# Three convolution taps of the first tile on TensorE, first weight residuals in two parts, one exchange ahead of a load, and the last two output sums reordered

## The edit

Taps 0 to 2 of tile 0's main channels become three matmuls with diagonal matrices that ScalarE builds from the identity; VectorE does taps 3 to 6 and adds the sum from PSUM. The first three weight pieces are rounded and subtracted in columns 0 to 255 and 256 to 767 apart. Tile 1 is rounded one hidden tile earlier, and its exchanges are issued one weight piece earlier. For the last two hidden tiles of the whole run the products for the rest channels come first, and the store of the last tile is in two parts.

```diff
@@ TensorE
+            def first_taps():
+                pe.wait_ge(xT_copied, 2)
+                pe.wait_ge(halo_ready, 1)
+                for k in range(PE_TAPS):                      # PE_TAPS = 3
+                    pe.wait_ge(tap_square, k + 1)
+                    mm = pe.matmul(hp[:, 2, :].rearrange("p (b s) -> p b s", b=B), diagonals[:, k, :], xT[:, 0:B, k:k + P],
+                                   start=k == 0, stop=k == PE_TAPS - 1)
+                mm.then_inc(conv_part, 1)
             turn_x(0)
+            first_taps()
             turn_x(1)
@@ first_tiles
-                    pe.wait_ge(*low_of(part))
+                    pe.wait_ge(w1_lo, part + 1)
@@ in1
-                if prev is None and t == T1 // 2:
-                    pe.wait_ge(*low_of(SECOND_HALF))
+                if prev is None and t in (2, T1 // 2):
+                    pe.wait_ge(*low_of(2 if t == 2 else SECOND_HALF))
@@ end
+            def last_out2():
+                for t in (T2 - 2, T2 - 1):
+                    pe.wait_ge(lo2_done, T2 * (NB - 1) + t + 1)
+                    mm = outward_rest(wo2, column_of(t), t % RING, False, t == T2 - 1)
+                mm.then_inc(rest_summed, 1)
+                for t in (T2 - 2, T2 - 1):
+                    outward_main(wo2, column_of(t), t % RING, False, t == T2 - 1).then_inc(out2_done, 1)
-            rest_ = trailing((2, NB - 1))
-            some_of(rest_)
-            some_of(rest_)
+            some_of(trailing((2, NB - 1)))
+            last_out2()
             turn_last(NB - 1)
@@ ScalarE
             xT_copy(0)
+            for k in range(PE_TAPS):
+                act.activation(diagonals[:, k, :], ident[:], ACT.Copy, scale=taps[:, 0, k:k + 1]).then_inc(tap_square, 1)
             piece_hi(0)
@@ z_copy, last tile
+                    act.wait_ge(rest_summed, 1)
+                    act.copy(acc_up[:, 1, :], acc[:, 3, :]).then_inc(z_copied, 1)
+                    act.wait_ge(out2_done, T2 * NB)
+                    act.copy(acc_up[:, 0, :], acc[:, 2, :]).then_inc(z_copied, 1)
@@ gated, first tile
-                    if t == 10 and prev is None:
+                    if t == 9 and prev is None:
                         x0_round(j + 1)
@@ VectorE
-                for k in range(K):
-                    tap(0, 0, k, K + k)
-                    if k == 0:
-                        x0_rest_low(0, 1)
-                piece_lo(0)
+                main = y0[:, 0:B, :]
+                dve.tensor_scalar(main, xT[:, 0:B, PE_TAPS:PE_TAPS + P], taps[:, 0, PE_TAPS:PE_TAPS + 1], None, ALU.mult) \
+                   .then_inc(conv_step, PE_TAPS)
+                x0_rest_low(0, 1)
+                for k in range(PE_TAPS + 1, K):
+                    tap(0, 0, k, K + k - 1)
+                dve.wait_ge(conv_part, 1)
+                dve.wait_ge(conv_step, TAPS - 1)
+                dve.tensor_tensor(main, main, hp[:, 2, :].rearrange("p (b s) -> p b s", b=B), ALU.add) \
+                   .then_inc(conv_step, 1)
+                for n in range(2):
+                    first_lo(n, 0)
                 x0_low(0, 2)
...
-                        if t == 10:
+                        if t == 9:
                             x0_low(j + 1)
                             x0_rest_low(j + 1)
...
             keep_halo(0)
-            for n in range(1, FIRST):
-                piece_lo(n)
+            first_lo(2, 0)
+            for n in range(3):
+                first_lo(n, 1)
+            piece_lo(3)
@@ SyncE
-            for n in range(FIRST, PIECES1 + 7):
+            for n in range(FIRST, PIECES1 + 6):
                 load_piece(n)
             swap_x0(1)
             spread_x0(1)
-            for n in range(PIECES1 + 7, len(pieces)):
+            for n in range(PIECES1 + 6, len(pieces)):
                 load_piece(n)
+            def store_last(j):
+                to = out_v[j * P:(j + 1) * P, :, :]
+                sp.wait_ge(o_last, 1)
+                sp.dma_start(to[:, :, P:D], o_sb[:, :, P:D]).then_inc(o_room, 16)
+                sp.wait_ge(turn_copied, 2)
+                sp.wait_ge(o_last, 2)
+                sp.dma_start(to[:, :, 0:P], o_sb[:, :, 0:P]).then_inc(o_room, 16)
```

More of the change, by code:

```diff
@@ L35, in conv_gated_squared_mlp @@
     TAPS = 2 * K
+    PE_TAPS = 3
     EARLY = 1
@@ L83, in conv_gated_squared_mlp @@
         ident = sb("ident", [P, P])
+        diagonals = hid_t[:, 0, 0:PE_TAPS * P].rearrange("p (k c) -> p k c", c=P)
         o_sb = stage[:, 0, 0:B * D].rearrange("p (b d) -> p b d", b=B)
@@ L150, in conv_gated_squared_mlp @@
         taps_ready = sem("taps_ready")
+        conv_part = sem("conv_part")
+        rest_summed = sem("rest_summed")
         x_turned = sem("x_turned")
@@ L165, in conv_gated_squared_mlp @@
         xT_copied = sem("xT_copied")
+        tap_square = sem("tap_square")
         halo_ready = sem("halo_ready")
@@ L181, in conv_gated_squared_mlp, with inward1 @@
         o_last = sem("o_last")
-        def inward1(k, c0, n):
+        def inward1(k, c0, n, cuts=()):
+            bounds = [0, *cuts, n]
             return ([(w_gate[LOWER[k], c0:c0 + n], 0, R), (w_val[UPPER[k], c0:c0 + n], R, P)], n,
-                    [(0, n, w1[:, 2 * k, c0:c0 + n], w1[:, 2 * k + 1, c0:c0 + n])])
+                    [(a, b, w1[:, 2 * k, c0 + a:c0 + b], w1[:, 2 * k + 1, c0 + a:c0 + b])
+                     for a, b in zip(bounds, bounds[1:])])
         def inward2(k, c0, n):
@@ L205, in out_piece @@
             return ([(tiles, 0, P)], None, places)
-        pieces = [inward1(k, 0, CHUNK) for k in FIRST_SLICES] + [out_piece(w_out1, wo1, 0)]
+        pieces = [inward1(k, 0, CHUNK, (2 * P,)) for k in FIRST_SLICES] + [out_piece(w_out1, wo1, 0)]
         FIRST = len(pieces)
@@ L228, in low_of @@
             if n < PIECES1:
-                return w1_lo, split_upto[n]
+                return w1_lo, split_upto[max(n, 2)]
             return w2_lo, split_upto[n] - split_upto[PIECES1 - 1]
@@ L317, in store @@
             def store(j):
[L318 to L322, removed]
-                sp.dma_start(out_v[bass.ds(j * P, P), :, :], o_sb).then_inc(o_room, 16)
+                sp.wait_ge(o_turned, O_SQUARES * (j + 1))
+                sp.dma_start(out_v[bass.ds(j * P, P), :, :], o_sb).then_inc(o_room, 16)
+            def store_last(j):
[5 more added lines that the diff above has]
+                sp.dma_start(to[:, :, 0:P], o_sb[:, :, 0:P]).then_inc(o_room, 16)
             sp.sem_inc(o_room, 16)
@@ L365, in _ @@
             store(NB - 2)
-            store(NB - 1)
-            sp.wait_ge(o_room, 16 * (NB + 1))
+            store_last(NB - 1)
+            sp.wait_ge(o_room, 16 * (NB + 2))
         @block.gpsimd
@@ L478, in in2, with outward_main, outward_rest @@
                 up.then_inc(hid_ready, 1)
-            def outward(wo, col, slot, first, last, main_room, rest_room):
+            def outward_main(wo, col, slot, first, last):
                 h, l = hi[:, slot, :], lo[:, slot, :]
-                hi_w, lo_w, rest_w = wo[:, col, 0:P], wo[:, col, P:2 * P], wo[:, col, 2 * P:2 * D]
-                if first and main_room:
-                    pe.wait_ge(*main_room)
+                hi_w, lo_w = wo[:, col, 0:P], wo[:, col, P:2 * P]
                 for w, v, s, e in ((hi_w, h, first, False), (lo_w, h, False, False), (hi_w, l, False, last)):
                     pe.matmul(acc[:, 0, :], w[lower], v[lower], start=s, stop=e)
[L488 to L491, removed]
+                    mm = pe.matmul(acc[:, 2, :], w[upper], v[upper], start=s, stop=e)
+                return mm
+            def outward_rest(wo, col, slot, first, last):
+                rest_w = wo[:, col, 2 * P:2 * D]
+                for v, s, e in ((hi[:, slot, :], first, False), (lo[:, slot, :], False, last)):
                     pe.matmul(acc[:, 1, :], rest_w[lower], v[lower], start=s, stop=e)
@@ L494, in outward @@
                 return mm
+            def outward(wo, col, slot, first, last, main_room, rest_room):
+                if first and main_room:
+                    pe.wait_ge(*main_room)
+                outward_main(wo, col, slot, first, last)
+                if first and rest_room:
+                    pe.wait_ge(*rest_room)
+                return outward_rest(wo, col, slot, first, last)
             def room(prev):
@@ L697, in z_copy @@
             def z_copy(j):
-                act.wait_ge(out2_done, T2 * (j + 1))
-                for n in (1, 0) if isinstance(j, int) and j == NB - 1 else (0, 1):
-                    act.copy(acc_up[:, n, :], acc[:, 2 + n, :]).then_inc(z_copied, 1)
+                if isinstance(j, int) and j == NB - 1:
+                    act.wait_ge(rest_summed, 1)
+                    act.copy(acc_up[:, 1, :], acc[:, 3, :]).then_inc(z_copied, 1)
+                    act.wait_ge(out2_done, T2 * NB)
+                    act.copy(acc_up[:, 0, :], acc[:, 2, :]).then_inc(z_copied, 1)
+                else:
+                    act.wait_ge(out2_done, T2 * (j + 1))
```

(10 more changed lines are left out.)

## The computation

```python
# x: (4, 4096, 192)  weight: (8 heads, 7 taps)
w = softmax(weight, axis=-1)
x = causal depthwise convolution of x over the sequence, 7 taps, 24 channels to a head   # (16384, 192)
x = (sigmoid(x @ w_gate) * (x @ w_val)) @ w_out1      # hidden 1536
x = (relu(x @ w_in2) ** 2) @ w_out2                   # hidden 2048
```

## Where the time went without the edit

| | before |
|---|---|
| median of 3 runs | 2351.21 us |
| the profiled execution | 2351.51 us |
| its span | 2349.8 us |
| TensorE busy | 2329.1 us, 99% |
| VectorE busy | 1886.9 us, 80% |
| ScalarE busy | 1274.5 us, 54% |
| share of TensorE in the chain that ended last | 99% |

### Its profile

How to read it: one execution, slowest core, us unless ns; L and a number is a source line. 1 busy time by engine, 2 the same in 40 slices (tenths; PEclk the granted TensorE clock), 3 DMA queues, 4 the chain that set the end, 5 groups by cost and what they waited for, 6 DMA issues and landing times.

```text
span 2349.8 us, 54270 instructions
## 1 busy us (share of the span) xinstructions
PE 2329.1 (99%) x20512; PEld 1993.3 (85%) x20512; DVE 1886.9 (80%) x3968; ACT 1274.5 (54%) x2338; POOL 149.0 (6%) x121
## 2 busy tenths in 40 slices
PE   7999999999999999999999999999999999999999
PEld 6888888888888888888888888888888888888888
DVE  7778788787787887887878878788787787887856
ACT  4545555455554455545555545555555555455555
POOL 1200000000000000000000000000000000000000
PEclk9999999999999999999999999999999999999999
DMA  6111111111111111101111111111111110111101
GB/s 159 39 39 42 36 47 41 33 47 29 47 46 28 47 29 49 47 25 47 31 47 47 29 45 40 36 47 42 31 47 29 47 49 25 47 29 49 41 22 34
DMA packets 93167, 99.28 MB, mean 42 GB/s; under 512 B 8208, under 2 KB 77328, under 8 KB 93136
## 3 DMA queue, kind: packets, MB, share of 16 engines
q1 hardware_dynamic: 92880, 98.27, 16.7%
q10 hardware_dynamic: 256, 0.59, 0.1%
HBM read 19.27 MB, written 12.58 MB: 14 GB/s over the span
## 4 chain that ended last, share of the span: by engine, by line
PE 99%; DVE 0%; DMA 0%; issue 0%; ACT 0%; SPq 0%; DVEq 0%; ACTq 0%
PE hp L439 52%; PE acc L488 24%; PE acc L493 16%; PE hp L438 4%; PE acc L487 2%; PE acc L492 1%; DVE y L847 0%; DMA xin<-in_x_dram 0%; DVE w L787 0%; DVE hid_t L799 0%; PE acc L533 0%; DVE xs L820 0%; ACT act_t L651 0%; SPq L276 0%; DVE y_rest L824 0%
## 5 line engine op out<-in xcount | busy, mean ns | idle before, releaser
L438 PE MATMUL hp<-xs,w 64*128 64x512 f32 x5760 | 1399.6, 387 | 5.4 <-DVE xs L820 3.8
L439 PE MATMUL hp<-xs,w 64*128 64x512 f32 x5760 | 1399.7, 387 | 0.0
L439 PEld LDWEIGHTS hp<-xs,w 64*128 64x128 f32 x5760 | 1061.3, 184 | 182.2
L438 PEld LDWEIGHTS hp<-xs,w 64*128 64x128 f32 x5760 | 1061.3, 184 | 12.7 <-DVE xs L820 4.2
L813 DVE TENSOR_TENSOR lo<-hid_t,hi 128x512 fp32r<-128x512 f32 x896 | 613.9, 688 | 63.8 <-ACT hi L621 59.8
L651 ACT ACTIVATE act_t<-hp 128x512 f32<-128x512 f32 x384 | 230.2, 599 | 697.9 <-PE hp L438 697.9
L487 PE MATMUL acc<-hi,wo 64*128 64x512 f32 x1792 | 549.0, 386 | 0.0
L488 PE MATMUL acc<-hi,wo 64*128 64x512 f32 x1792 | 549.0, 386 | 0.0
L654 ACT ACTIVATE act_t<-hp 128x512 f32<-128x512 f32 x512 | 302.6, 597 | 186.4 <-PE hp L438 183.3
L799 DVE TENSOR_TENSOR hid_t<-hp,act_t 128x512 f32<-128x512 f32 x384 | 265.1, 690 | 158.7 <-ACT act_t L651 150.3
L488 PEld LDWEIGHTS acc<-hi,wo 64*128 64x128 f32 x1792 | 329.8, 184 | 57.0
(11 more groups left out here) (75 smaller groups left out, 2132.1 us busy)
## 6 DMA issues: line engine op xcount, KB each, us to landing
xs<-xs SPq DMA_DIRECT2D x160, 256.0 KB, 3.7
xs<-y_rest SPq DMA_DIRECT2D x128, 128.0 KB, 3.1
out_dram<-stage SPq DMA_DIRECT2D x32, 384.0 KB, 2.6
xin<-in_x_dram SPq DMA_DIRECT2D x30, 384.0 KB, 3.2
moved<-y_parts SPq DMA_DIRECT2D x32, 128.0 KB, 2.2
moved<-z_parts SPq DMA_DIRECT2D x31, 128.0 KB, 2.2
stage<-in_moe_w_out_dram SPq DMA_DIRECT2D x7, 384.0 KB, 3.9
stage<-in_moe_w_in_dram SPq DMA_DIRECT2D x12, 128.0 KB, 2.9
```

Source lines behind the costliest of these rows:

```text
L438: low = pe.matmul(hp[:, 2 * pair, :], w[lower, wk, c], xs[lower, xk, :], start=s, stop=e)
L439: up = pe.matmul(hp[:, 2 * pair + 1, :], w[upper, wk, c], xs[upper, xk, :], start=s, stop=e)
```

## Timing with the edit

The edit hardly moved the run time (-0.19%).

| | before | after |
|---|---|---|
| median of 17 runs | 2351.20 us (2350.50 to 2351.96) | 2346.70 us (2346.51 to 2347.04) |
| ratio, 95% interval | | 0.9981 (0.9974 to 0.9988) |
| the profiled execution's span | 2349.8 us | 2344.9 us |
| TensorE busy | 2329.1 us | 2331.7 us |

The change takes 4.5 us off (2351.20 − 2346.70), 0.19%. The forecast was 3.5 us and 2347.7 us, with 2346.0 to 2349.2 as its range.

The account below looks back on a forecast made before the run. TensorE is busy 99% of the span and the loop's code is unchanged, so only start, tile 1's idle stretch and tail can give time: 1.6 + 0.9 + 1.0 = 3.5 us less, 2347.7 us, range 2346.0 to 2349.2.

Parts of the forecast that it names:

- Three places, the loop untouched: TensorE's span: only what precedes its first matmul, the idle stretch where tile 1 begins and the tail can give time.
- VectorE's chain, 1.7 us less: Before TensorE's start: three taps (0.78 us each) leave VectorE, an addition of about 0.7 comes; about 1.7 us less.
- Tap matmuls of 1.7 us, three in 5.1, done at 13.5: TensorE before its first product: three tap matmuls run from about 8.4 to 13.5 us, just in time for 13.7.
- The rival in which they cost twice that: At the start: tap matmuls end near 18.6 us, TensorE starts 3.1 us later than before, total 2352.4 us.
- The start at its faster level, but capped by the swap and a weight piece, 1.6 us in all: TensorE's start: near 15.9 us, perhaps at its faster level; swap and weight piece cap the gain at 1.6 (0.9 to 2.6).
- The input load ahead of the swap: At the start: the swap stands behind a later input load, part of what caps the gain at 1.6 us.
- Tile 1, 0.9 us: Where tile 1 begins: TensorE's 0.89 us idle goes, as the spread comes 3 us earlier; gain 0.9 us.
- The end, 1.0 us: After the last matmul: main addition 0.6 us sooner, one copy less before the store, smaller last store; gain 1.0 us.

## Review

### Why the prediction was right, and where its sizes were off

The change takes 4.5 us off, and the main cause is the start, half of it: with the three tap matmuls taken out and all seven taps back on VectorE the kernel took 2348.95 us, 2.25 more than the changed one's 2346.70. That half splits again. With seven taps on VectorE and the matmuls run with their sums unused it took 2348.20 us. So 1.50 us is VectorE's shorter chain, and 0.75 is left for TensorE's faster pace in its first products. The earlier rounding and exchanges of tile 1 are worth 1.10 us (2347.80 with them late), the reordered end with its two stores 1.16 us (2347.86 with the old one). These sum to 4.51 us of the 4.50 measured. So the two-part weight residuals, which were not tried alone, have nothing left by this sum, give or take the few tenths by which medians wander here. The traces give them 0.1 us at most up to the first product: from the first transposes to it, it is 11.68 us before and 11.58 with seven taps and the residuals in parts.

- **Three places, the loop untouched.** Right: from tile 1's first product to the end of the last one it is 2285.64 us before and 2285.50 after, and the prices of the three places close the sum.
- **VectorE's chain, 1.7 us less.** Measured 1.5. The three accumulating taps saved are 2.36 us (4.68 before, 2.32 after); the addition took 0.69 of that back, and 0.28 us went to waiting for the tap matmuls, which the forecast had at nothing. From the first transposes to the first product the traces have 1.46 us less, 10.22 after 11.68.
- **Tap matmuls of 1.7 us, three in 5.1, done at 13.5.** Right but for a little: six instructions in 5.46 us, from 8.14 to 13.60, 1.8 us a tap. The rival in which they cost twice that fell. They are now on the path, though: VectorE waits for them, so by these numbers a fourth tap on TensorE would lengthen it by some 1.8 us (an estimate).
- **The start at its faster level, but capped by the swap and a weight piece, 1.6 us in all.** This term of the sum was mis-sized; it measured 2.25. The prediction priced the pace at nothing, as all of it would be waited away. The faster level came: from the second on, the first pairs of products (one on each half of TensorE) went 0.23 us apart, where before they went 0.43 apart up to the eleventh. The swap (the exchange of main channels between the partition halves, which the third slice needs) took back only part: TensorE waited for it 1.06 us. The input load ahead of the swap did not hold it back, as the prediction had it. That load was issued at 14.30 us (14.21 before), and the swap at 15.73, as soon as VectorE's residual was there (15.70). From there it was 4.1 us to the third slice. With the matmuls run for nothing behind a fill, 2.8 us lay between load and swap (16.32, 19.12) instead of 1.4, and it was 4.2 us, no less. Whether other transfers slow the swap was not tried. For a weight piece TensorE did not wait at all. The piece rounded at 23.96 us before was no measure of its load's landing. ScalarE simply came to it then, after its first activation; in the changed kernel the same rounding is at 21.88, after 0.45 us of waiting for the load, which was issued 0.8 us earlier (17.95 instead of 18.72).
- **Tile 1, 0.9 us.** Measured 1.10. The spread (the copies of the rest channels that tile 1 needs) started 2.5 us earlier than in the kernel with tile 1 late, where 3 was forecast, and with that the idle stretch is gone. Before, the first pair after the idle stretch also took 0.31 us to the next (57.76 to 58.07) instead of 0.23, which was not counted.
- **The end, 1.0 us.** Measured 1.16: 0.88 up to the store's issue; the other 0.3 goes with the smaller last store. VectorE's main addition starts 0.65 us after the last product, and 1.31 before; 0.6 sooner was forecast.

The total came out 1.0 us above the forecast of 3.5 since three terms were under-sized (by 0.65, 0.20 and 0.16 us), the start most of all.

The pace was tested twice because the first test could be read another way. In the trace with seven taps and no matmuls the first transposes waited for their input until 6.19 us, in the one with matmuls run for nothing they began at 5.53. From there on the two differed by 0.2 us, where the medians differ by 0.75. With a fill ahead of the first transposes, so that both began at 7.56 us, the medians were 2350.87 and 2350.07 us, 0.80 apart. So the pace alone can make a difference of this size. In the kernels without the fill the share of the input's arrival stays open: the traces of the four kernels whose tap matmuls run begin at 5.53 or 5.54 us, the two without them at 5.91 and 6.19, though the loads are issued at the same times and the matmuls come later. One trace of each doesn't show whether that is chance.

### What to carry to other kernels

When a kernel is bound by TensorE, time lies only in its head, its gaps and its tail, and a ledger of those three, each priced by undoing it, should close on the measured difference, within what the medians wander. Count the pace of TensorE's first products as a term of its own, and ask which transfer the faster products will then meet; here the transfer took back part of the gain, not all. The time at which an in-order engine took up a piece of data is not the time at which the data arrived: look at whether its row has a wait.

### What the runs showed that was not expected

**The pace of the first products, and the granted clock beside it.** The view of windows gives busy time, PEclk and DMA for two stretches; in the kernel with seven taps, no matmuls and the fill, of the lower-half products (line 452) alone, in the first two slices and then in the third:
```profile
core 0: us, PE busy (x) PEld busy (x), PEclk, DMA share, GB/s
19.10:23.90 4.80, 4.75 (x11) 3.76 (x12) 1.00 0.65 176
24.40:25.60 1.20, 1.20 (x7) 0.92 (x5) 1.00 0.98 261
```
The granted clock reads 1.00 in both, yet products of 512 columns start 0.43 us apart in the first stretch (512 columns in 0.43 us are 1190 a us: the level of 1.2 GHz) and 0.23 us apart in the second (2230 a us: the level of 2.4 GHz). The starts of the products tell the level here, and the PEclk column does not. The idle time ahead of them was 4.73 us in that kernel and 1.13 us where matmuls had run.

The Trainium skill, "TensorE: Matmul & The Clock Gate", section "What's actually happening", says that "the default state is throttled, and activity releases the throttle". The trace agrees: after the tap matmuls the first real products are at the faster pace from the start.

**The spread of the runs.** Kernels with slow first products spread 1.5 us (before, 17 runs), 1.3 us and 1.1 us (seven taps, without and with the fill). Those in which TensorE had worked just before spread less, but not all by much: 0.25 us (matmuls for nothing, with the fill), 0.5 us (the changed kernel), and 0.9 us in the other three (matmuls for nothing without the fill, where one run makes 0.6 of it; tile 1 late; the old tail). In the three traces with slow first products the pace rose in the eleventh, ninth and twelfth pair, and each slow pair costs 0.20 us more. The same section of the Trainium skill says that the point of the rise varies from run to run. Here it differs between three traces, each of another kernel; no run here shows it for one kernel. That the rise's place makes the wider spread was not isolated.
